# Small fp32 products of an attention unit gathered in two groups, and four inner blocks at a time in the last layers, in a fused attention and two-layer-pair kernel

**Profiler page.** How to read it: one execution, slowest core, us unless ns; L and a number is a source line. 1 busy time by engine, 2 the same in 40 slices (tenths; PEclk the granted TensorE clock), 3 DMA queues, 4 the chain that set the end, 5 groups by cost and what they waited for, 6 DMA issues and landing times.

```text
span 1062.9 us, 25961 instructions
## 1 busy us (share of the span) xinstructions
PE 1033.9 (97%) x10320; PEld 890.9 (84%) x10320; DVE 653.7 (61%) x1711; ACT 505.6 (48%) x1134; POOL 6.8 (1%) x34
## 2 busy tenths in 40 slices
PE   7889999999999999999999999999999999999998
PEld 6777778788878878888888888999989999999897
DVE  7999987888788878887876344333324333343333
ACT  6776666556555555556555434332323323233222
POOL 2000000000000000000000000000000000000000
PEclk9999999999999999999999999999999999999999
DMA  6641102111211121121200610101001010010000
GB/s 179 196 136 39 39 17 68 39 39 39 70 39 42 48 59 49 50 54 60 48 17 2 228 69 25 35 1 60 1 1 60 1 60 1 1 59 0 30 0 30
DMA packets 65699, 52.91 MB, mean 50 GB/s; under 512 B 29233, under 2 KB 58033, under 8 KB 65585
## 3 DMA queue, kind: packets, MB, share of 16 engines
q1 hardware_dynamic: 65152, 51.04, 16.4%
q10 hardware_dynamic: 432, 0.30, 0.1%
HBM read 41.88 MB, written 9.44 MB: 48 GB/s over the span
## 4 chain that ended last, share of the span: by engine, by line
PE 79%; DVE 11%; ACT 6%; issue 3%; DVEq 0%; POOL 0%; ACTq 0%; POOLq 0%
PE psum L786 24%; PE psum L788 23%; PE psum L787 23%; ACT rz L974 3%; PE psum L618 2%; DVE rd L1315 1%; PE psum L610 1%; PE psum L694 1%; DVE w_lo L1471 1%; PE psum L699 1%; DVE g_lo L1471 1%; PE psum L728 1%; PE psum L767 1%; DVE state L1386 1%; PE psum L771 1%
## 5 line engine op out<-in xcount | busy, mean ns | idle before, releaser
L949 ACT CAST g_hi<-g_full 128x512 fp32r<-128x512 f32 x168 | 104.2, 620 | 361.6 <-PE psum L788 207.2
L1471 DVE TENSOR_TENSOR g_lo<-g_full,g_hi 128x512 fp32r<-128x512 f32 x168 | 115.8, 689 | 220.4 <-ACT g_hi L949 220.4
L786 PE MATMUL psum<-x_hi,w_hi 128*128 128x512 f32 x432 | 177.4, 411 | 2.3 <-issue 1.3
L788 PE MATMUL psum<-x_hi,w_lo 128*128 128x512 f32 x432 | 169.6, 393 | 0.0
L787 PE MATMUL psum<-x_lo,w_hi 128*128 128x512 f32 x432 | 169.2, 392 | 0.0
L788 PE MATMUL psum<-w_hi,g_lo 128*128 128x384 f32 x384 | 128.9, 336 | 0.0
L786 PE MATMUL psum<-w_hi,g_hi 128*128 128x384 f32 x384 | 128.8, 335 | 0.0
L787 PE MATMUL psum<-w_lo,g_hi 128*128 128x384 f32 x384 | 128.6, 335 | 0.0
L974 ACT ACTIVATE rz<-rd,head_mask 96x256 f32<-96x256 f32 x220 | 100.0, 503 | 21.6 <-DVE rd L1315 21.2
L786 PEld LDWEIGHTS psum<-x_hi,w_hi 128*128 128x128 f32 x432 | 81.5, 189 | 19.8 <-issue 2.1
L1536 DVE SCALAR_TENSOR_TENSOR g_full<-psum,g_full 128x512 f32<-128x512 f32 x96 | 65.9, 687 | 52.1 <-ACT g_full L1198 52.1
(11 more groups left out here) (139 smaller groups left out, 1792.5 us busy)
## 6 DMA issues: line engine op xcount, KB each, us to landing
w_raw<-in_moe_w_out SPq DMA_DIRECT2D x7, 768.0 KB, 7.7
vt<-in_v SPq DMA_DIRECT2D x48, 96.0 KB
vn<-in_v SPq DMA_DIRECT2D x48, 96.0 KB, 2.6
x_scratch<-x_out SPq DMA_DIRECT2D x18, 256.0 KB, 2.3
x_in<-x_scratch SPq DMA_DIRECT2D x6, 768.0 KB, 4.7
out_y<-o_sb SPq DMA_DIRECT2D x5, 768.0 KB, 4.0
rt<-in_r SPq DMA_DIRECT2D x39, 96.0 KB
kt<-in_k SPq DMA_DIRECT2D x39, 96.0 KB
```

What stands on the lines that cost most here:

```text
L786: mm(o, a_hi, b_hi, start=first, stop=False, skip_group_check=True)
L788: return mm(o, a_lo, b_hi, start=False, stop=last, skip_group_check=True)
L949: return nc.scalar.copy(hi, src).then_inc(ready, 1)
L1471: return tt(lo, src, hi.bitcast(F32), SUB).then_inc(ready, 1)
```

**Timings so far.**

| | before |
|---|---|
| median of 3 runs | 1066.7 us (1066.18 to 1067.13) |
| profiled execution, its own time | 1064.42 us |
| its span in the trace | 1062.9 us |
| PE busy | 1033.9 us (97%) |
| DVE busy | 653.7 us (61%) |
| ACT busy | 505.6 us (48%) |
| mean granted clock of TensorE | 0.997 |

**Task.**

```python
def _attn_ref(r, k, v, w, u):           # (4, 8, 768, 48) each, u (8, 48)
    for t in range(S):
        cur = einsum('bhd,bhe->bhde', u[None] * kt, vt)
        y[:, :, t] = einsum('bhd,bhde->bhe', rt, state + cur)
        state = wt[:, :, :, None] * state + einsum('bhd,bhe->bhde', kt, vt)

x = y.transpose(0, 2, 1, 3).reshape(3072, 384)
gate = 1.0 / (1.0 + exp(-(x @ w_gate)))             # 384 x 1536
x = (gate * (x @ w_val)) @ w_out                    # 1536 x 384
g = maximum(x @ w_in, 0.0) ** 2                     # 384 x 2048
out = g @ w_out2                                    # 2048 x 384
```

**Change tried.** In the attention unit, the transposes of `rf` and `tb` move from behind slot 0 to ahead of `attend` of the unit before, and that of `kg` right behind that `attend`, into the FAR bank; for the first unit of a chunk `kg` is transposed when the chunk opens. `transpose_keys` moves from slot 6 to slot 5 behind the level products, and `key_value` of the unit before follows it there, now in the VAL bank, where it waits for the gating of the block before and the next val product waits for the state's update (`sup`). VectorE's `next_state` moves from slot 4 to slot 6, ahead of `near_weights`. In the second pair of layers four `hidden` blocks are followed by four `project` blocks where it was two and two, and the squares get four sets of buffers, of which two lie where `x_hi` and `x_lo` were.

```diff
--- before.py
+++ after.py
@@ -111,6 +111,11 @@
         x_lo = common.put("x_lo", [P, KC, TOK], F32R)
 
         rd_early = Region(common.at - 4 * TOK).put("rd_early", [HD, B, C])
+        late = Region(x_at)
+        q_full = late.put("q_full", [P, 2, TOK])
+        q_hi = late.put("q_hi", [P, 2, TOK], F32R)
+        q_lo = late.put("q_lo", [P, 2, TOK], F32R)
+        assert late.at <= common.at
         g_full = common.put("g_full", [P, 2, TOK])
         g_hi = common.put("g_hi", [P, 2, TOK], F32R)
         g_lo = common.put("g_lo", [P, 2, TOK], F32R)
@@ -172,6 +177,13 @@
         def rd_of(n):
             return rd_early if in_first_chunk(n) and n % 2 == 1 else rd_usual
 
+
+        QUAD = 4
+
+        def squares(f):
+
+            k = f % QUAD
+            return [x[:, k % 2, :] for x in ((g_full, g_hi, g_lo) if k < 2 else (q_full, q_hi, q_lo))]
 
         w3r = Region(w1.at)
         w3_hi = w3r.put("w3_hi", [P, KC, F2 * P], F32R)
@@ -644,10 +656,7 @@
             def pair_levels(n):
                 pe.wait_ge(taken_k.sem, taken_k.after(n, NL))
                 at_least(pe, far_ready, n)
-                for l in (6, 5, 4):
-                    pair_level(l)
-                at_least(pe, sup.sem, sup.after(n - 1, 3))
-                for l in (2, 3):
+                for l in reversed(LEVELS):
                     last = pair_level(l)
                 last.then_inc(lev_done, 1)
 
@@ -729,31 +738,29 @@
                               start=True, stop=True)
                 last.then_inc(kv_done, 1)
 
-            def attention(c, g, slot):
+            def open_chunk(c):
+                n = c * G
+                transpose_block(kg, tr_kg, FAR, [(blk.sem, blk_after(n, "kG0")), (rd_ready, n + 1)])
+
+            def attention(c, m, g, slot):
                 n = c * G + g
-                if slot == 1 and g == 0:
-                    pe.wait_ge(xlo_ready, c * KC)
-                if slot == 0 and g > 0:
-
-                    transpose_block(rf, tr_rf, TR, [(blk.sem, blk_after(n, "rF3")), (kh_ready, n)])
-                    at_least(pe, y_ready, n)
+                if slot == 5:
+                    pair_levels(n)
+                    transpose_keys(n)
+                    pe.wait_ge(g_ready, m * F1 + FPU * g + 2)
+                    key_value(n - 1, (g - 1) % 2, VAL)
+                elif slot == 8 and g == G - 1:
+                    pe.wait_ge(kh_ready, n + 1)
+                    pe.wait_ge(ysm.sem, ysm.after(n, 7))
+                    pe.wait_ge(y_ready, n)
+                    transpose_x(c, 0)
+                    attend(n, c, g)
+                elif slot == 8:
+                    transpose_block(rf, tr_rf, TR, [(blk.sem, blk_after(n + 1, "rF3")), (kh_ready, n + 1)])
+                    pe.wait_ge(near.sem, near.after(n, 12))
                     nc.tensor.transpose(psum[0:HD, MISC, TB_COLS], tb[:, :, :], ident[:, :]).then_inc(tr_tb, 1)
-                elif slot == 1:
-
-                    transpose_block(kg, tr_kg, TR, [(blk.sem, blk_after(n, "kG0")), (td_ready, n + 1)])
-
-                    key_value(n - 1, (g - 1) % 2)
-                elif slot == 5:
-                    pair_levels(n)
-                elif slot == 6:
-                    transpose_keys(n)
-                elif slot == 8:
-                    if g == G - 1:
-                        pe.wait_ge(kh_ready, n + 1)
-                        pe.wait_ge(ysm.sem, ysm.after(n, 7))
-                        pe.wait_ge(y_ready, n)
-                        transpose_x(c, 0)
                     attend(n, c, g)
+                    transpose_block(kg, tr_kg, FAR, [(blk.sem, blk_after(n + 1, "kG0"))])
 
             def transpose_next(n, tb_bank):
 
@@ -861,12 +868,12 @@
                 for g in range(G):
                     for slot in range(SLOTS):
 
-                        first = g == 0 and slot == 1
-                        if first:
-                            attention(c, g, slot)
+                        if slot == 0 and g == 0:
+                            open_chunk(c)
+                        if slot == 7:
+                            pe.wait_ge(sup.sem, sup.after(c * G + g - 1, 3))
                         feed(m, FPU * g + slot // 3, slot % 3)
-                        if not first:
-                            attention(c, g, slot)
+                        attention(c, m, g, slot)
                 transpose_rest(c, last)
                 down(m, F1 - 1)
 
@@ -904,13 +911,14 @@
                 if first_tile and f == 0:
                     pe.wait_ge(x2_ready, NC * KC)
                 pe.wait_ge(qlo_ready, t * F2 + f + 1)
+                _, s_hi, s_lo = squares(f)
                 for j in range(J):
                     if f == 0 and j < J // 2:
                         at_least(pe, o_ready, t * (J // 2))
                     elif f == 0:
                         at_least(pe, o_ready2, t * (J // 2))
                     cols = slice(j * P, (j + 1) * P)
-                    last = three(psum[:, j, 0:DM], g_hi[:, f % 2, cols], g_lo[:, f % 2, cols],
+                    last = three(psum[:, j, 0:DM], s_hi[:, cols], s_lo[:, cols],
                                  w4_hi[:, f, :], w4_lo[:, f, :], f == 0, f == F2 - 1)
                     if at_end:
                         last.then_inc(end_done, 1)
@@ -918,25 +926,24 @@
                     last.then_inc(out_done, 1)
 
             def tile(t, parity, first_tile=False):
-                for f in range(0, F2, 2):
-                    hidden(t, f, parity)
-                    if first_tile and f == 0:
-                        down(NC - 1, F1 - 1)
-                    hidden(t, f + 1, parity)
-                    if f > 0:
-                        project(t, f - 2, first_tile)
-                        project(t, f - 1, first_tile)
-                    elif not first_tile:
-                        project(t - 1, F2 - 2, False)
-                        project(t - 1, F2 - 1, False)
+                for f0 in range(0, F2, QUAD):
+                    for f in range(f0, f0 + QUAD):
+                        hidden(t, f, parity)
+                        if first_tile and f == 0:
+                            down(NC - 1, F1 - 1)
+                    for f in range(f0, f0 + QUAD):
+                        if f0 > 0:
+                            project(t, f - QUAD, first_tile)
+                        elif not first_tile:
+                            project(t - 1, F2 + f - QUAD, False)
 
             tile(0, 0, first_tile=True)
             tile(1, 1)
             with pe.Fori(1, NC // 2) as t2:
                 tile(t2 * 2, 0)
                 tile(t2 * 2 + 1, 1)
-            project(NC - 1, F2 - 2, False)
-            project(NC - 1, F2 - 1, False, at_end=True)
+            for f in range(F2 - QUAD, F2):
+                project(NC - 1, f, False, at_end=f == F2 - 1)
 
 
 
@@ -1038,9 +1045,10 @@
                 n = c * G + g
                 if slot == 0:
                     take_rf(n, TR)
+                    act.wait_ge(y_done, n)
                     take_totals(n, MISC)
+                    take_kg(n, FAR)
                 elif slot == 1:
-                    take_kg(n, TR)
                     set_aside(n, 2)
                 elif slot == 2:
                     set_aside(n, 3)
@@ -1136,8 +1144,8 @@
             def first_slots(c, m):
 
 
+                take_kg(c * G, FAR)
                 feed(m, 0, 1)
-                take_kg(c * G, TR)
                 set_aside(c * G, 3)
                 feed(m, 0, 2)
                 set_aside(c * G, 4)
@@ -1189,16 +1197,20 @@
             def tile(t, parity, first_tile=False, last_tile=False):
                 for f in range(F2):
                     F = t * F2 + f
-                    if f == 1 and not first_tile:
+                    s_full, s_hi, _ = squares(f)
+                    if f == QUAD and not first_tile:
                         take_result(t - 1)
                     act.wait_ge(h_done, F + 1)
-                    at_least(act, qlo_ready, F - 1 if f > 0 else F)
+                    at_least(act, qlo_ready, F + 1 - QUAD if f >= QUAD else t * F2)
                     if first_tile and f < 2:
                         act.wait_ge(down_done, NC * F1 - 1 + f)
-                    nc.scalar.activation(g_full[:, f % 2, :], psum[:, h_bank(f), :], ACT.Relu).then_inc(relu_ready, 1)
+                    nc.scalar.activation(s_full, psum[:, h_bank(f), :], ACT.Relu).then_inc(relu_ready, 1)
                     act.wait_ge(q_ready, F + 1)
-                    at_least(act, out_done, F - 1 if f > 0 else F)
-                    split_hi(g_hi[:, f % 2, :], g_full[:, f % 2, :], qhi_ready)
+                    if f >= QUAD:
+                        act.wait_ge(out_done, F + 1 - QUAD)
+                    elif not first_tile:
+                        act.wait_ge(out_done, t * F2 + f + 1 - QUAD)
+                    split_hi(s_hi, s_full, qhi_ready)
                     if first_tile and f == 0:
                         store_tile(NC - 1)
```

(11 more changed lines are left out.)

**Forecast.** TensorE was taken to set the time nearly everywhere, so only order and waits could pay. Inner units 2.7 us saved, first units 2.5 given back, second pair 1.7 saved: 1.9 us, giving 1064.8 us, range 1060.5 to 1068.5.

**Effect.** Faster: a run takes 0.62% less time than it did.

| | before | after |
|---|---|---|
| median of 4 runs | 1066.44 us (1065.58 to 1067.13) | 1060.06 us (1059.91 to 1060.36) |
| ratio, 95% interval | | 0.9938 (0.9924 to 0.9952) |
| span of the profiled execution | 1062.9 us | 1058.5 us |

A forecast was written before the change was run, and what follows sets the result against it.

The forecast's parts named there:

- What bounds the kernel: Whole kernel: TensorE sets the time nearly everywhere, busy 97% of the span, so only product order and waits can pay.
- the price of a switch in an inner unit: Attention, inner units: five small groups become two, at 0.08 us or less each; 0.18 us a unit, 2.7 us saved over 15.
- The first unit of a chunk: Attention, five chunks: keys' products no longer fill the levels' wait, up to 0.68 us lost less 0.18; 2.5 us given back.
- The second pair of layers: Hidden and project: 48 alternations become 24, 0.07 us a pair, 1.7 us saved; four buffers are enough.
- The strongest way to the other side: Slot 7's val product waits for VectorE's state update, 0.3 us in 20 units, levels lose full 0.68: about 1069.5 us.

**Why the prediction of 1064.8 us was wrong.**

**What bounds the kernel was read rightly.** The prediction said that TensorE sets the time and that only the order of its products and waits can pay. The same 10320 products take less, and what the change does not touch moved by 0.3 us at most.

**The step that failed is the price of a switch in an inner unit, 0.18 us predicted and 0.33 us measured.** The prediction took "0.08 or less" for each of three small groups that go, from the large products behind the keys' products in the chain of waits. That group is of full-width products. Two of the returns to large products that the change removes, behind the levels and behind attend, come directly from products in tiles of 32 columns, and there the first large product takes 0.34 us instead of 0.227. Nine large products behind them take 2.18 us instead of 2.04, 0.28 us lost in the two places of a unit; now a small full-width product comes behind the tile ones and loses 0.04 to 0.06 us, 0.10 in the two places. That is 0.18 of the 0.33 us, and the main cause of the outcome. The returns behind full-width products give 0.11 us, or 0.04 for each group that goes, less than the 0.06 that the prediction allowed, and the level products themselves run 0.04 us shorter. All this is read from the starts in the two traces, as means of six units.

Two runs bear it out. With the kg transposes alone moved away from attend, so that large products follow attend directly again and there is one group more, a unit took 24.09 us instead of 23.97: 0.115 us. Four extra full-width transposes a unit, once together and once spread over four places, differed by 0.03 us a group in the transposes and large products, and by 0.07 with a pause in the level products that came along; what makes that pause stays open. A return from the levels was not run alone. The 15 inner units gave 4.7 us in the trace, where 2.7 were predicted. With the second pair of layers put back as it was, the kernel still took 1061.98 us against 1060.06 with the whole change and about 1066 before.

**Why those switches are dear.** Where no wait comes between, a large product followed by tile products takes 0.32 us to the next start, and the one behind them 0.34. Eight small tile products put between large ones in four places of a unit cost 0.50 us a place. The Trainium skill says under "TensorEngine Tiling (Array Packing)", Key Properties, that switching the tiling mode, not just the tile, drains TensorE. The 0.09 us ahead and 0.11 us behind agree with that, though no run shows the drain itself. A look at the first large product alone would have misled the other way: behind a full-width transpose it takes 0.31 us, but the transpose then takes 0.03 us from start to start instead of 0.105. Only whole units compared say what a group costs.

**The first unit of a chunk: 2.5 us given back predicted, 1.2 us measured.** This is the second step that missed, and in the same direction. The prediction held that keys' products behind the levels no longer fill the wait for the levels' chain. In chunks 1, 3 and 4 the first unit does cost more, 0.85, 0.46 and 0.36 us, but in chunks 2 and 5 it costs 0.20 and 0.29 us less. With these products put back to their early place in first units alone, the passage into chunks 3 and 4 became 0.68 and 0.63 us shorter, and into chunks 2 and 5 not at all (0.04 and 0.14 us longer); in chunk 1 the first unit became 1.1 us shorter and the next two 1.0 us longer. The prediction took the keys' products in their early place as free. In chunk 5 they are not: the val product stands behind them, VectorE waits 0.47 us for it, and the chain that feeds the levels takes 13.1 us from VectorE's first operation. With these products gone and kg transposed a slot earlier it takes 12.5; with the earlier kg alone it gained nothing. In chunks 3 and 4 VectorE stands idle for 2.5 us where its loop jumps back, the chain takes 11.6 us with the keys' products in either place, and there they do cost their time behind the levels.

**The second pair of layers: 1.7 us predicted, 1.3 us measured.** The mechanism held: the first products behind each alternation have the same starts as before, and a tile in the middle takes 66.44 us instead of 66.72, 0.28 for four pairs fewer. The missing part is one wait of 0.3 us for VectorE's squares at the start of the last tile.

**The strongest way to the other side came in chunk 1 alone.** The feared wait of slot 7's val product for the state update shows three times in the whole trace, 1.7 us in all, and always in chunk 1; no unit of chunks 2 to 5 has it. The time that the prediction gave for this case, 1069.5 us, does not follow from its terms: 0.3 us in 20 units and 0.18 more in five chunks, on top of 1064.8, make 1071.7.

By traces the sum is -4.7 + 1.2 - 1.3 = -4.8 us, with +0.4 us in what the change does not touch; the prediction had -2.7 + 2.5 - 1.7 = -1.9. The medians fell by 6.4 us, 1.9 more than the traces, and no trace explains that part; the later medians of the kernel before are up to 1.2 us lower. The measured 1060.06 us lies 0.4 us under the range.

**What to carry to other kernels.**

Price a switch by the kind of product next to the large ones: compare whole units, start to start, and read a group of each kind. Then split the difference by product, as a part of it can lie elsewhere in the unit. When small products must be mixed with large ones, gather them, and put those in narrow tiles in the middle of a group with full-width ones behind, so that large products never follow a tile directly. Before charging a moved product to every iteration, ask which engine's chain sets the wait in each, also where a loop jumps back, and whether the product was free where it stood.

**What the runs showed of the hardware.**

- A full-width transpose of 128 columns costs 0.105 us among its like, and 0.03 us more when it stands alone between large products. A group of eight products in 32-column tiles between large ones costs 0.50 us.
- Going over to products in tiles of 32 columns costs 0.09 us, whether a large product or a transpose stands ahead: 0.32 us instead of 0.227 for a large product, 0.20 instead of 0.11 for a transpose. Behind tile products the first large one loses 0.11 us, and the first full-width transpose 0.04 to 0.06.
- After a switch back, the second to eighth large products take 0.224 to 0.240 us from start to start in the kernels before and after, before they settle at 0.227.
- VectorE stood idle for 2.4 to 2.7 us at the loop's jumps into chunks 3 and 4 in every trace, with no wait that the profile shows; where chunk 5 follows the loop without a jump there was no such gap.
